# Queries first for the first pair of heads, and each batch's loads on a queue of its own

## The edit

Group 0's k, v and q are now all loaded by batch: batch 0 on SyncE's queue into partitions 0 to 63, batch 1 on ScalarE's into partitions 64 to 127. Before, k lay with one head of the pair in each half of the partitions and came whole on SyncE's queue, v likewise on ScalarE's. For the first pair q is issued ahead of k and v; for the others k, v, q stay in that order. The two loads of the gain vector move from GpSimd's queue to SyncE's, behind the first pair. `kv` takes the new layout, with one bank for each batch, and its evictions stay within their partitions. TensorE now turns the first q before the first `kv`; the warm-ups are 12 and 13 matmuls of 128 columns where they were 3 and 2 of 512, and stand before the turns and between turns and `kv`. VectorE evicts the turned q before its share of kv. In the second weight pair of the feed-forward `last_sum` goes ahead of `flush(0, 0)`. Group 1's k and v loads become four transfers a pair instead of two.

```diff
--- before.py
+++ after.py
@@ -91,7 +91,7 @@
 
     PIECES = [(c, slice(s * PART, (s + 1) * PART)) for c in range(2) for s in range(2)]
 
-    WARM = (3, 2)
+    WARM = (12, 13)
 
 
     LAST_PRODS, LAST_TURNS = (6, 7, 3), (2, 6, 7)
@@ -289,16 +289,10 @@
 
             return 2 * pp % G_HALVES == G_HALVES - 1
 
-        def heads(G, h, which):
-
-
-            dst = kvq[staged(G, h)[0]][:, which, :].rearrange("p (b e) -> p b e", b=2)
-            return dst, (k, v)[which][2 * G:2 * G + 2, 2 * h:2 * h + 2].rearrange("b h (p t) d -> (h p) b (t d)", t=ROWS)
-
-        def queries(h, bb):
-
-            dst = kvq[h][bb * HALF:(bb + 1) * HALF, 2, :].rearrange("p (h e) -> p h e", h=2)
-            return dst, q[bb, 2 * h:2 * h + 2].rearrange("h (p t) d -> p h (t d)", t=ROWS)
+        def heads(G, h, which, bb):
+
+            dst = kvq[staged(G, h)[0]][bb * HALF:(bb + 1) * HALF, which, :].rearrange("p (h e) -> p h e", h=2)
+            return dst, (k, v, q)[which][2 * G + bb, 2 * h:2 * h + 2].rearrange("h (p t) d -> p h (t d)", t=ROWS)
 
         def head_by_tiles(h, bb, odd):
 
@@ -308,6 +302,10 @@
         def by_tiles(G, h, t):
 
             return (kvq[0][:, 2, :] if G else q_tiles[h][:])[:, t * P:(t + 1) * P]
+
+        def load_order(h):
+
+            return (0, 1, 2) if h else (2, 0, 1)
 
         def raw_half(c):
 
@@ -465,15 +463,20 @@
                 sp.wait_ge(kv_mm, before + 1)
                 sp.wait_ge(qT_mm, JS * (before + 1))
                 for which in range(2):
-                    sp.dma_start(*heads(1, h, which)).then_inc(kv_in[0], 16)
+                    for bb in range(2):
+                        sp.dma_start(*heads(1, h, which, bb)).then_inc(kv_in[0], 16)
                 for bb in range(2):
                     for odd in range(2):
                         sp.dma_start(*head_by_tiles(h, bb, odd)).then_inc(q_in[0], 16)
 
 
             for h in range(PAIRS):
-                sp.dma_start(*heads(0, h, 0)).then_inc(kv_in[h], 16)
-                sp.dma_start(*queries(h, 0)).then_inc(q_in[h], 16)
+                for which in load_order(h):
+                    sp.dma_start(*heads(0, h, which, 0)).then_inc(q_in[h] if which == 2 else kv_in[h], 16)
+                if h == 0:
+                    for half in range(2):
+                        sp.dma_start(gcol[half * HALF:(half + 1) * HALF, 0:1],
+                                     g_norm.rearrange("(p a) -> p a", a=1)).then_inc(g_in, 16)
             sp.dma_start(*raw_half(0)).then_inc(raw_in[0], 16)
 
             sp.wait_ge(q_in[PAIRS - 1], 32)
@@ -508,10 +511,6 @@
             pool.wait_ge(consts, 2)
             nc.gpsimd.affine_select(out=ident[:], in_=ident[:], compare_op=ALU.not_equal, fill=1.0, base=0,
                                     pattern=[[-1, P]], channel_multiplier=1).then_inc(consts, 1)
-
-            for half in range(2):
-                nc.gpsimd.dma_start(gcol[half * HALF:(half + 1) * HALF, 0:1],
-                                    g_norm.rearrange("(p a) -> p a", a=1)).then_inc(g_in, 16)
 
             def ready(u, step, src):
                 n = weight(u, step)
@@ -693,20 +692,19 @@
                     pe.wait_ge(*turn[bank])
 
             def kv(G, h):
-
                 buf, fill = staged(G, h)
                 b0, b1 = BANK_D, BANK_D + 1
-                pe.wait_ge(kv_in[buf], 32 * fill)
+                pe.wait_ge(kv_in[buf], 64 * fill)
                 if (G, h) == (0, 1):
                     pe.wait_ge(kv_kept2, 1)
                 wait_turn(b0)
                 wait_turn(b1)
                 for t in range(ROWS):
-                    for odd, bank in enumerate((b0, b1)):
-                        rows = slice(odd * HALF, odd * HALF + HD)
-                        for bb in range(2):
-                            cols = slice(bb * SEQ + t * HD, bb * SEQ + (t + 1) * HD)
-                            mm = pe.matmul(ps[bb * HALF:(bb + 1) * HALF, bank, 0:HD],
+                    for bb, bank in enumerate((b0, b1)):
+                        rows = slice(bb * HALF, (bb + 1) * HALF)
+                        for odd in range(2):
+                            cols = slice(odd * SEQ + t * HD, odd * SEQ + (t + 1) * HD)
+                            mm = pe.matmul(ps[odd * HALF:odd * HALF + HD, bank, 0:HD],
                                            kvq[buf][rows, 0, cols], kvq[buf][rows, 1, cols],
                                            start=(t == 0), stop=(t == ROWS - 1))
                 mm.then_inc(kv_mm, 1)
@@ -984,17 +982,14 @@
 
             def warm(count):
                 for _ in range(count):
-
-                    zeros = wt[:, 0:2, :].rearrange("p a n -> p (a n)")
-                    pe.matmul(ps[:, first_bank(1, 0), :], ident[:], zeros, start=True, stop=True)
+                    pe.matmul(ps[:, BANK_D, 0:P], ident[:], ident[:], start=True, stop=True)
 
             pe.wait_ge(consts, 3)
-            pe.wait_ge(cleared, 1)
             warm(WARM[0])
-            kv(0, 0)
-            warm(WARM[1])
             for j in range(JS):
                 q_turn(0, 0, j, first_bank(0, j))
+            warm(WARM[1])
+            kv(0, 0)
             for h in range(PAIRS):
                 for j in range(JS):
                     if h > 1:
@@ -1067,14 +1062,14 @@
                 act.wait_ge(kv_mm, n + 1)
                 if n >= 2:
                     act.wait_ge(o_mm, JS * (n - 1))
-                act.wait_ge(cleared, 2)
-                for odd, bank in enumerate((BANK_D, BANK_D + 1)):
-                    if n == 0 and odd:
+                act.wait_ge(cleared, 1)
+                for bb, bank in enumerate((BANK_D, BANK_D + 1)):
+                    if n == 0 and bb:
 
                         continue
-                    rows = slice(odd * HALF, odd * HALF + HD)
-                    for bb in range(2):
-                        cp = nc.scalar.copy(kv_sb[rows, h % 2, bb, rows], ps[bb * HALF:(bb + 1) * HALF, bank, 0:HD])
+                    for odd in range(2):
+                        rows = slice(odd * HALF, odd * HALF + HD)
+                        cp = nc.scalar.copy(kv_sb[rows, h % 2, bb, rows], ps[rows, bank, 0:HD])
                 cp.then_inc(kv_kept, 1)
 
             def qT_keep(G, h, j, bank):
@@ -1268,8 +1263,8 @@
                 next_round(pp, 5)
 
             for h in range(PAIRS):
-                nc.scalar.dma_start(*heads(0, h, 1)).then_inc(kv_in[h], 16)
-                nc.scalar.dma_start(*queries(h, 1)).then_inc(q_in[h], 16)
+                for which in load_order(h):
+                    nc.scalar.dma_start(*heads(0, h, which, 1)).then_inc(q_in[h] if which == 2 else kv_in[h], 16)
             nc.scalar.dma_start(*raw_half(1)).then_inc(raw_in[0], 16)
             act.wait_ge(consts, 3)
 
@@ -1314,9 +1309,8 @@
 
         @block.vector
         def _(dve):
-            nc.vector.memset(wt[:, 0:2, :], 0.0).then_inc(cleared, 1)
             nc.vector.memset(kv_sb[:], 0.0).then_inc(cleared, 1)
-            dve.wait_ge(cleared, 2)
+            dve.wait_ge(cleared, 1)
 
             def qT_keep(G, h, j, bank):
                 i = UNITS * G + JS * h + j
@@ -1517,9 +1511,8 @@
 
 
                 half_sum(1)
-
+                last_sum()
                 flush(0, 0)
-                last_sum()
                 norm(at + 1)
                 half_sum(2)
                 dve.wait_ge(*x_summed(0, 4))
@@ -1673,14 +1666,14 @@
             def second_kv_keep():
 
                 dve.wait_ge(kv_mm, 1)
-                rows = slice(HALF, HALF + HD)
-                for bb in range(2):
-                    cp = nc.vector.tensor_copy(kv_sb[rows, 0, bb, rows], ps[bb * HALF:(bb + 1) * HALF, BANK_D + 1, 0:HD])
+                for odd in range(2):
+                    rows = slice(odd * HALF, odd * HALF + HD)
+                    cp = nc.vector.tensor_copy(kv_sb[rows, 0, 1, rows], ps[rows, BANK_D + 1, 0:HD])
                 cp.then_inc(kv_kept2, 1)
 
-            second_kv_keep()
             for j in range(JS):
                 qT_keep(0, 0, j, first_bank(0, j))
+            second_kv_keep()
             for h in range(PAIRS):
                 for j in range(JS):
                     sums(0, h, j)
```

## What the kernel has to compute

```python
# attention without softmax: q, k, v are (4, 8, 576, 64) f32
kv = np.einsum('bhsd,bhse->bhde', k, v)
out = np.einsum('bhsd,bhde->bhse', q, kv)
rms = np.sqrt(np.mean(out * out, axis=-1, keepdims=True) + 1e-06)
attn = out / rms * g_norm
x = attn.transpose(0, 2, 1, 3).reshape(2304, 512)
# first feed-forward: w_in (512, 2048), w_out (2048, 512)
h = x @ w_in
x = (h * (1 / (1 + np.exp(-h)))) @ w_out
# second feed-forward: w_a, w_b (512, 1536), w_out2 (1536, 512)
result = (x @ w_a) * (x @ w_b) @ w_out2
```

## Baseline

| | |
|---|---|
| median of 3 runs | 872.12 us (870.73 to 873.16) |
| the profiled execution's own time | 873.16 us |
| its span | 871.2 us |
| TensorE (PE) busy | 859.5 us, 99% |
| GpSimd (POOL) busy | 611.2 us, 70% |
| VectorE (DVE) busy | 509.7 us, 59% |
| ScalarE (ACT) busy | 278.8 us, 32% |
| granted TensorE clock, mean | 0.998 |
| PE busy tenths, first five of 40 slices | 7 8 9 9 9 |
| DMA busy tenths, first five of 40 slices | 9 6 5 4 1 |

### One profiled run, no edit

How to read it: one execution, slowest core, us unless ns; L and a number is a source line. 1 busy time by engine, 2 the same in 40 slices (tenths; PEclk the granted TensorE clock), 3 DMA queues, 4 the chain that set the end, 5 groups by cost and what they waited for, 6 DMA issues and landing times.

```text
span 871.2 us, 16097 instructions
## 1 busy us (share of the span) xinstructions
PE 859.5 (99%) x6208; PEld 813.5 (93%) x6208; DVE 509.7 (59%) x776; ACT 278.8 (32%) x465; POOL 611.2 (70%) x891
## 2 busy tenths in 40 slices
PE   7899999999999999999999999999999999999998
PEld 5799999999999999999999999999999999999997
DVE  3665656757886666665765355365484553554536
ACT  3764534534543323222522122121242221211220
POOL 2666545666578777766778697797889876877760
PEclk9999999999999999999999999999999999999999
DMA  9654123111011101111101111121011330210104
GB/s 292 166 156 106 49 69 64 50 49 49 26 49 49 49 26 50 50 49 49 49 25 49 50 50 49 25 66 58 25 49 49 110 96 25 74 49 25 49 25 109
DMA packets 46906, 55.56 MB, mean 64 GB/s; under 512 B 11632, under 2 KB 32368, under 8 KB 46832
## 3 DMA queue, kind: packets, MB, share of 16 engines
q1 hardware_dynamic: 44032, 49.55, 19.8%
q10 hardware_dynamic: 2736, 4.98, 1.8%
q0 software_dynamic: 64, 0.00, 0.0%
HBM read 49.81 MB, written 4.72 MB: 63 GB/s over the span
## 4 chain that ended last, share of the span: by engine, by line
PE 97%; DMA 1%; DVE 1%; issue 0%; ACT 0%; POOL 0%; ACTq 0%
PE ps L777 49%; PE ps L863 8%; PE ps L864 8%; PE ps L865 8%; PE ps L885 6%; PE ps L887 6%; PE ps L886 6%; PE ps L794 3%; PE ps L737 2%; PE ps L747 1%; DMA kvq<-in_q_dram 1%; PE ps L723 1%; PE ps L709 1%; DVE o_sb L1350 0%; DVE stat L1331 0%
## 5 line engine op out<-in xcount | busy, mean ns | idle before, releaser
L777 PE MATMUL ps<-x_hi,w_hi 128*128 128x288 f32 x1064 | 229.8, 297 | 0.5 <-issue 0.3
L777 PE MATMUL ps<-x_lo,w_hi 128*128 128x288 f32 x1064 | 228.1, 296 | 0.0
L777 PE MATMUL ps<-x_hi,w_lo 128*128 128x288 f32 x1064 | 226.8, 295 | 0.0
L777 PEld LDWEIGHTS ps<-x_hi,w_hi 128*128 128x128 f32 x1064 | 179.0, 188 | 13.6 <-issue 5.1
L777 PEld LDWEIGHTS ps<-x_hi,w_lo 128*128 128x128 f32 x1064 | 171.7, 189 | 0.0
L777 PEld LDWEIGHTS ps<-x_lo,w_hi 128*128 128x128 f32 x1064 | 169.9, 188 | 0.0
L1142 ACT COPY kept<-ps 128x576 f32<-128x576 f32 x114 | 73.2, 642 | 288.0 <-PE ps L777 287.6
L523 POOL TENSOR_SCALAR w_hi<-wt 128x256 fp32r<-128x256 f32 x152 | 69.9, 460 | 123.5 <-PE ps L777 116.4
L1473 DVE TENSOR_TENSOR xy<-xy,ps 128x384 f32<-128x384 f32 (+1 forms) x188 | 94.0, 510 | 89.0 <-PE ps L865 88.7
L863 PE MATMUL ps<-g_hi,d_hi 128*128 128x384 f32 x384 | 129.0, 336 | 0.2
L864 PE MATMUL ps<-g_lo,d_hi 128*128 128x384 f32 x384 | 128.9, 336 | 0.0
(11 more groups left out here) (112 smaller groups left out, 1236.2 us busy)
## 6 DMA issues: line engine op xcount, KB each, us to landing
raw<-in_moe_w_out_dram SPq DMA_DIRECT2D x28, 512.0 KB, 3.6
raw<-in_moe_w_in_dram SPq DMA_DIRECT2D x15, 512.0 KB, 3.4
raw<-in_moe_w_a_dram SPq DMA_DIRECT2D x12, 512.0 KB, 3.5
raw<-in_moe_w_b_dram SPq DMA_DIRECT2D x12, 512.0 KB, 3.5
kvq<-in_k_dram SPq DMA_DIRECT2D x8, 576.0 KB, 5.3
out_dram<-xy SPq DMA_DIRECT2D x26, 128.0 KB, 2.4
kvq<-in_v_dram ACTq DMA_DIRECT2D x4, 576.0 KB, 13.7
kvq<-in_v_dram SPq DMA_DIRECT2D x4, 576.0 KB, 5.9
```

What stands on the lines that cost most here:

```text
L777: mm = pe.matmul(ps[:, bank + s, 0:PART], w, x[:, n, c, s * PART:(s + 1) * PART], start=(begins and first), stop=last, skip_group_check=no ...
```

## Measured

New time over old: 1.0051, so slower.

| | before | after |
|---|---|---|
| median | 872.03 us (870.73 to 873.16, 5 runs) | 876.52 us (875.52 to 877.40, 5 runs) |
| ratio after / before | | 1.0051, 95% interval 1.0038 to 1.0065 |
| the profiled execution's own time | 873.16 us | 877.59 us |
| its span | 871.2 us | 875.8 us |

A forecast was written before the change was run, and what follows sets the result against it. TensorE was taken as the bound, back to back from about 60 us. The opening's 10.08 + 1.88 = 11.96 us against 12.01 gained 0.05 us, the sum cost 0 to 0.5: forecast 871.8 us, no change, range 869.4 to 874.0.

The forecast's parts named there:

- Only a shift of the opening reaches the end: From about 60 us on TensorE is back to back (99% busy over the span), so only a shift of the first 12 us counts.
- The last piece lands at about 10 us, the rest takes 1.88 us, so 11.96 us: First pair: last landing 10.08 us plus k-v products and eviction 1.88 us gives 11.96 us against 12.01, a gain of 0.05.
- The premise of 350 to 400 GB/s: Opening loads: the queues move the first pair's same 1.77 MB at about 350 to 400 GB/s for most of that time.
- The term for its way to the first products: First pair, after the last landing: k-v products and their eviction take 1.88 us, against 1.93 us for the q path replaced.
- The two warm-ups fit into the waits: Opening on TensorE: both warm-ups cost about what they did and fit into the waits for loads.
- The path from the second pair on: From the second pair on q stays last, a path of latencies; 40 more warm-up records move it perhaps 0.5 us either way.
- the issue wait: TensorE's 1.99 us wait marked "issue", on the path from the second pair on, before the change.
- The guess of an instruction fetch: The 1.99 us wait marked "issue" was taken for an instruction fetch held up by the loads.
- The sum ahead of the copy: Second weight pair: the 1.34 us sum before the first accumulation copy delays one bank's release; TensorE has other work: 0 to 0.5 us.
- The loads by batch: First pair's loads: same 1.77 MB, no reason seen for the last piece to land at another time than about 10 us.
- The gain loads: Small loads queued behind the first pair's half-width k and v, named only in the 875 us slower case.
- the bad case: Strongest slower way: half-width k and v with gain loads behind land 2 us late, issue wait grows 1 us: 875 us.

## Afterwards

### Why the prediction was wrong

The prediction was 871.8 us, no change, within 869.4 to 874.0. Measured were 876.52 us against 872.03 us, ratio 1.0051.

**The main cause.** Loading q first for the first pair, and turning it before the first k-v product, puts that product behind the last landing. In the kernel with this order and its narrow warm-ups as the only change, the time was 877.87 us, 5.0 us above the kernel before (ratio 1.0060, 1.0048 to 1.0072); its first feed-forward product started at 43.86 us instead of 38.32. Two things make it up in the traces. First, the products of q with kv start later, at 13.19 us in the changed kernel instead of 12.01 (13.69 with the order alone). Second, from there to the first feed-forward product it takes 28.3 us instead of 26.3. TensorE stands still for its instructions for 1.40 and 3.03 us instead of 1.99 us once (2.67 and 4.13 us with the order alone), and works at 1.2 GHz for 5.7 us instead of 3.4, so that nine transposes of q, 1.20 us at 2.4 GHz, take 2.18 us. The first stall takes little by itself: before the change TensorE waited 2.1 us for VectorE in about that place. All idle time of this stretch together is 4.95 us instead of 4.42 in the changed kernel (6.96 us with the order alone), and the clock costs about (5.7 - 3.4) / 2 = 1.1 us more.

**The second cause.** VectorE now makes a sum of 1.36 us ahead of the copy-out of the first tile of the first feed-forward's second product: 1.3 to 1.5 us. With the copy put first again and nothing else undone the kernel took 875.01 us instead of 876.52, and the wait of TensorE behind it was 0.18 us instead of 1.66.

Step by step:

- "Only a shift of the opening reaches the end": right in kind. In eleven profiles the time behind the first feed-forward product was 834.5 to 835.0 us with the sum in its old place and 836.0 to 836.1 us in its new one. In the profiled executions 41.46 - 38.32 = 3.1 us of the loss lie ahead of that product and 1.3 us behind it, together the 4.4 us between them. The 3.1 us are 1.2 us until the first product of q with kv and 2.0 us from there.
- "The last piece lands at about 10 us, the rest takes 1.88 us, so 11.96 us": wrong by 1.23 us. The last load of v was issued at 2.44 us and took 8.2 us, so it landed at 10.6 us. The premise of 350 to 400 GB/s for most of the time was misread already: between 3 and 10 us the kernel before moved 353, 415, 403, 272, 145, 212 and 396 GB/s. The term for its way to the first products was too small as well: from the start of the k-v product over its eviction to the products of q it took 13.19 - 11.12 = 2.07 us, and the 1.88 us stopped at the end of the eviction.
- "The two warm-ups fit into the waits": wrong by up to 0.5 us. The second lot ran from 8.13 to 11.2 us, and the k-v product stood behind it on TensorE, half a microsecond after v was there. In another execution with the same opening, that with the copy put first again, v came last instead, at 11.0 us.
- The path from the second pair on was held to stay as it is, but for 40 more warm-up records, which move the issue wait by perhaps half a microsecond either way: this is the step that failed most. From the first products of q with kv to the first feed-forward product it took 2.0 us more. The warm-up records by themselves are not the reason: in the order of before they made the kernel no slower (870.80 us, ratio 0.9988). The guess of an instruction fetch fits what was found. The stalls come at fixed counts of TensorE's program, some 124 matmul records with their weight loads apart (217 to 219, 341 to 344, 466 or 467), in every kernel tried, and each ended 2.6 to 3.5 us after the start of the microsecond in which a packet moved on the instruction queue. The question to ask was how soon TensorE gets from one such edge to the next. The edge ahead of the first stall lies 124 records before it, in the changed kernel 35 records into the first k-v product, at about 11.7 us. From there the rest of that product, the products with q and most of the next k-v product follow with 1.0 us of pauses in all, and TensorE is at the next edge at 16.60 us, 4.9 us later. The block was there at 18.00 us, 6.3 us after the edge before. In the kernel before, the first k-v product was long done, and the same number of records reached to the end of the second pair's turns at about 18.8 us, 6.7 us after the edge before them at about 12.1 us. What comes next there started at 19.67 us, behind a wait for VectorE's copies, and no stall showed. For the second stall the edge before was passed at 18.00 us, and the next block was there 9 us later, at 27.16 us, so the time from edge to block is not a fixed one. The instruction packets moved in the microseconds from 15 and 24 us. This account is read and counted from the traces; no run isolated it.
- The sum ahead of the copy, "0 to 0.5 us, TensorE has other work": wrong. A k-v product needs both banks that such tiles use, and waited until the copy was done.
- The loads by batch were held to cost nothing. In the order of before they cost 2.2 us alone (874.61 us, ratio 1.0024), since transfers into half of the partitions moved 0.24 MB in a microsecond where whole ones moved 0.37 MB, and k and v landed 3.6 us later. In the changed kernel they are not what costs: made whole again, the kernel took 878.53 us, no less. The Trainium skill, "DMA: Bandwidth & Descriptors", section "Rules for kernel authors", advises one 128-partition transfer over two into separate halves. The rates agree with it; the time of the changed kernel did not follow them.
- The gain loads were named in the bad case as a danger. They delayed q of the second pair (with them on GpSimd's queue again its copy started at 16.03 us instead of 18.64), but cost nothing: 877.15 us without them on SyncE's queue, and 872.52 us with them there as the only change, ratio 0.9996.

The prediction's bad case (k and v 2 us late for their width and the gain loads, the issue wait 1 us longer, 875 us) came near the time, in part by luck. The long issue wait did grow by 1 us, from 1.99 to 3.03. But the last piece was 0.6 us late and not 2, and neither the width nor the gain loads cost anything in the changed kernel. What made up the time instead, the longer stretch at 1.2 GHz (about 1.1 us) and the sum (1.3 us), the case did not have. The chance of 0.12 for a slower kernel was too low.

What stays open: the parts don't add up. With whole loads and the old place of the sum, the gain loads on SyncE's queue went with 875.85 us and on GpSimd's with 877.87 us, the opposite of what their packets should do. The stalls were 1.38 + 2.76 + 0.52 us in the first and 2.67 + 4.13 us in the second, and the instruction packets moved in the microseconds from 15 and 25 us in the first and from 17 and 26 us in the second; why they came sooner wasn't found. And the order without its narrow warm-ups, with all else as before, wasn't run.

### What to carry to other kernels

When two inputs gate one product, ask what the critical engine can do with the one that lands first: here k and v allowed 72 matmul records of work while q landed. With q first, all of these came after the last landing. Count how fast an engine goes through its instructions while large loads run: a burst of several hundred short ones behind a landing can outrun their own delivery, as it seems to have done here. And a bank-freeing copy goes ahead of any sum that nobody waits for.

### What the hardware showed that was not expected

TensorE stood still for up to 4.13 us while the input loads ran, at the same counts of its program in all kernels, and by the packets below for its next instructions. In the DMA view, the microsecond from 24 us holds one instruction packet, shown as 0.02 MB, both before and after the change, and TensorE went on at 27.25 and 27.16 us. The line after the change:

```profile
q8 instruction: 1, 0.02, 6.9%
```

The Trainium skill, "Runtime: NRT & Kernel Launch", section "Instruction fetch mechanics", gives such blocks a size of 16 KiB, which agrees with the 0.84 MB of the 51 packets of that queue in the whole profile. The packet moved near the moment at which TensorE stood still (from 25.26 us before and 24.13 us after), and over all eleven profiles the stalls ended 2.6 to 3.5 us after the start of their packet's microsecond. So here the fetch was not hidden, against that section. Whether the loads' packets on the same engines held it back, no run shows by itself.
